# Score chunks 4 of two rounds split into halves, with VectorE making their high halves

**Trace summary.** The page is one execution under the profiler, slowest core; times in us unless marked ns, Lnnn a source line. Parts: engine busy times, 40 slices in busy tenths (PEclk is TensorE's granted clock), DMA queues, the critical chain, the costliest instruction groups (busy, mean ns, idle before and its releaser), DMA issues.

```text
span 1080.6 us, 13837 instructions
## 1 busy us (share of the span) xinstructions
PE 1074.6 (99%) x4872; PEld 901.2 (83%) x4872; DVE 817.7 (76%) x1249; ACT 577.6 (53%) x993; POOL 159.8 (15%) x164
## 2 busy tenths in 40 slices
PE   9999999999999999999999999999999999999998
PEld 8878878888888888888888888888888888899998
DVE  6898899986578876568777567777666877756877
ACT  8887665645464445455454455444545444545443
POOL 5341226410002210002210001121000111000000
PEclk9999999999999999999999999999999999999999
DMA  8724634354234334243332324333422443422430
GB/s 330 274 85 164 242 124 158 140 203 125 87 120 154 107 136 125 85 142 104 135 122 98 128 103 142 125 114 103 141 103 103 137 137 112 138 100 100 143 130 35
DMA packets 30437, 144.55 MB, mean 134 GB/s; under 512 B 3232, under 2 KB 4256, under 8 KB 30368
## 3 DMA queue, kind: packets, MB, share of 16 engines
q1 hardware_dynamic: 30368, 143.67, 38.2%
HBM read 119.14 MB, written 24.51 MB: 133 GB/s over the span
## 4 chain that ended last, share of the span: by engine, by line
PE 97%; ACT 1%; DMA 1%; DVE 0%; issue 0%; POOL 0%; SPq 0%; DVEq 0%; ACTq 0%
PE ps L1157 31%; PE ps L1161 31%; PE ps L1158 31%; PE ps L1188 2%; DMA kq<-in_kq_dram 1%; PE ps L1184 0%; PE ps L1185 0%; PE ps L1186 0%; PE ps L1165 0%; ACT vx L548 0%; POOL kq_split L433 0%; ACT raw L643 0%; PE ps L1232 0%; ACT w_in_hi L540 0%; PE ps L1236 0%
## 5 line engine op out<-in xcount | busy, mean ns | idle before, releaser
L1157 PE MATMUL ps<-yx,ring 128*128 128x512 f32 (+1 forms) x504 | 195.5, 388 | 0.3
L1161 PE MATMUL ps<-yx,ring 128*128 128x512 f32 (+1 forms) x504 | 194.3, 386 | 0.0
L1158 PE MATMUL ps<-yx,ring 128*128 128x512 f32 (+1 forms) x504 | 194.2, 385 | 0.0
L931 DVE TENSOR_TENSOR gp<-blocks,gp 128x512 fp32r<-128x512 f32 (+1 forms) x192 | 130.4, 680 | 73.1 <-ACT blocks L612 71.6
L630 ACT ACTIVATE gp<-second 128x512 fp32r<-128x512 f32 (+1 forms) x144 | 89.2, 624 | 175.9 <-DVE second L943 174.1
L606 ACT ACTIVATE gp<-blocks 128x512 fp32r<-128x512 f32 (+1 forms) x144 | 89.1, 619 | 130.7 <-DVE blocks L900 111.8
L1157 PE MATMUL ps<-gp,wo_hi 128*128 128x512 f32 (+1 forms) x384 | 148.0, 385 | 0.1
L1158 PE MATMUL ps<-gp,wo_lo 128*128 128x512 f32 (+1 forms) x384 | 147.9, 385 | 0.0
L1161 PE MATMUL ps<-gp,wo_hi 128*128 128x512 f32 (+1 forms) x384 | 147.8, 385 | 0.0
L888 DVE TENSOR_TENSOR u<-ps,s 128x512 f32<-128x512 f32 (+1 forms) x120 | 81.3, 678 | 83.3 <-PE ps L1161 83.2
L1157 PE MATMUL ps<-vx,ring 128*128 128x512 f32 (+1 forms) x336 | 130.2, 387 | 0.6 <-ACT blocks L612 0.3
(11 more groups left out here) (128 smaller groups left out, 1737.3 us busy)
## 6 DMA issues: line engine op xcount, KB each, us to landing
ring<-weight_slots SPq DMA_DIRECT2D x100, 896.0 KB, 4.6
weight_slots<-ring SPq DMA_DIRECT2D x20, 896.0 KB, 4.7
kq<-in_kq_dram SPq DMA_DIRECT2D x23, 512.0 KB, 5.1
v_raw<-in_v_dram SPq DMA_DIRECT2D x10, 512.0 KB, 4.8
out_dram<-second SPq DMA_DIRECT2D x5, 1024.0 KB, 8.3
piece<-in_w_out_dram SPq DMA_DIRECT2D x14, 256.0 KB, 3.5
w_in_raw<-in_w_in_dram SPq DMA_DIRECT2D x2, 1024.0 KB, 10.8
raw_gate<-in_w_gv_dram SPq DMA_DIRECT2D x6, 256.0 KB, 4.4
```

What stands on the lines that cost most here:

```text
L931: nc.vector.tensor_tensor(g_block(group, b, 1), block_tile(group, b), g_block(group, b, 0).bitcast(F32), ALU.subtract).then_inc(g_split, 1)
L1157: nc.tensor.matmul(acc, w_h, x_h, start=start, stop=False, skip_group_check=more)
L1158: nc.tensor.matmul(acc, w_l, x_h, start=False, stop=False, skip_group_check=more)
L1161: return nc.tensor.matmul(acc, w_h, x_l, start=False, stop=stop, skip_group_check=more)
```

**Timings so far.**

| what | value |
|---|---|
| time, median of 3 | 1084.35 us (1083.66 to 1084.74) |
| profiled execution, its own time | 1082.35 us |
| its span | 1080.6 us |
| PE busy | 1074.6 us (99%) |
| PEld busy | 901.2 us (83%) |
| DVE (VectorE) busy | 817.7 us (76%) |
| ACT (ScalarE) busy | 577.6 us (53%) |
| POOL (GpSimd) busy | 159.8 us (15%) |
| chain that ended last | PE 97%, ACT 1%, DMA 1% |

**Computes.**

```python
B, N, C = (1, 6016, 256)                       # q, k, v
qn = q / (np.linalg.norm(q, axis=1, keepdims=True) + 1e-06)
kn = k / (np.linalg.norm(k, axis=1, keepdims=True) + 1e-06)
s = kn.transpose(0, 2, 1) @ qn / tau           # 256 x 256, over N tokens
a = softmax(s)
x = v @ a
h = x @ w_in;  x = np.maximum(0.01 * h, h) @ w_out              # 256 -> 2048 -> 256
x = (sigmoid(x @ w_gate) * (x @ w_val)) @ w_out2                # 256 -> 1536 -> 256
```

**Change tried.** Slot 4 of rounds 1 and 2 becomes a chunk of halves. Its high half is made by VectorE (between its adds) instead of ScalarE, with a semaphore of its own, and its low half by GpSimd like the others. In those two rounds TensorE takes slot 3 ahead of slot 4. The halves no longer have a place per odd slot (three) but four places taken in turn in the order of use; whoever makes a high half waits until the chunk four before it in that order has been multiplied.

```diff
--- before.py
+++ after.py
@@ -153,8 +153,8 @@
         kq = at("kq", [KQ_SLOTS, CHUNK, 2 * C], F32, wo_at)
         sq = at("sq", [2, CHUNK, 2 * C], F32, wo_at + 4 * KQ_SLOTS * CHUNK * 2 * C)
         assert 4 * (KQ_SLOTS + 2) * CHUNK * 2 * C <= w2_at - wo_at
-        kq_split = at("kq_split", [KQ_SLOTS // 2, CHUNK, 4, C], F32R, raw_at)
-        assert 4 * KQ_SLOTS // 2 * CHUNK * 4 * C <= 4 * 8 * 8 * P
+        kq_split = at("kq_split", [4, CHUNK, 4, C], F32R, raw_at)
+        assert 4 * 4 * CHUNK * 4 * C <= 4 * 8 * 8 * P
         w_in_raw = at("w_in_raw", [CB, F1], F32, vx_at - 4 * CB * F1)
         assert vx_at - 4 * CB * F1 >= ring_at + 4 * 2 * 7 * P
         w_in_lo = at("w_in_lo", [CB, F1], F32R, w2_at)
@@ -193,8 +193,8 @@
         norm_sum, norm_mm, norm_root, att_step, e_done, eT_mm, eT_hi_done, eT_done = (
             sem(n) for n in ("norm_sum", "norm_mm", "norm_root", "att_step", "e_done", "eT_mm", "eT_hi_done",
                              "eT_done"))
-        kq_hi_done, kq_split_done, rq_mm, rq_copied = (
-            sem(n) for n in ("kq_hi_done", "kq_split_done", "rq_mm", "rq_copied"))
+        kq_hi_done, kq_hi_dve, kq_split_done, rq_mm, rq_copied = (
+            sem(n) for n in ("kq_hi_done", "kq_hi_dve", "kq_split_done", "rq_mm", "rq_copied"))
         w_in_hi_done, w_in_done = (sem(n) for n in ("w_in_hi_done", "w_in_done"))
         W_mm, W_copied = (sem(n) for n in ("W_mm", "W_copied"))
         RK = 3 + CB + 1
@@ -298,22 +298,37 @@
         O_BANKS = ((0, 0), (1, 0), (0, 1), (1, 1))
 
 
+        DVE_HIGH = (1, 2)
+
 
         SCORE_ORDER = [(0, 0), (0, 1), (0, 2), (0, 4), (0, 3)]
         for r in range(1, ROUNDS):
-            SCORE_ORDER += [(r, 0), (r - 1, 5), (r, 2), (r, 1), (r, 4), (r, 3)]
+            SCORE_ORDER += [(r, 0), (r - 1, 5), (r, 2), (r, 1)]
+            SCORE_ORDER += [(r, 3), (r, 4)] if r in DVE_HIGH else [(r, 4), (r, 3)]
         SCORE_ORDER += [(ROUNDS - 1, KQ_SLOTS - 1)]
 
         def split_chunk(r, slot):
-            return slot % 2 == 1 and (r, slot) not in ((0, 1), SCORE_ORDER[-1])
+            return (slot % 2 == 1 and (r, slot) not in ((0, 1), SCORE_ORDER[-1])) or (slot == 4 and r in DVE_HIGH)
 
         WHOLE_ORDER = [chunk for chunk in SCORE_ORDER if not split_chunk(*chunk)]
         SPLIT_ORDER = [chunk for chunk in SCORE_ORDER if split_chunk(*chunk)]
+
+        SPLIT_PLACES = 4
+        ACT_SPLITS = [chunk for chunk in SPLIT_ORDER if chunk[1] != 4]
+        DVE_SPLITS = [chunk for chunk in SPLIT_ORDER if chunk[1] == 4]
         assert SPLIT_ORDER == sorted(SPLIT_ORDER) and len(SCORE_ORDER) == CHUNKS
 
-        def raw_and_halves(slot, n):
+        def split_place(r, slot):
+            return kq_split[:, SPLIT_ORDER.index((r, slot)) % SPLIT_PLACES]
+
+        def split_place_free(engine, r, slot):
+            before = SPLIT_ORDER.index((r, slot)) - SPLIT_PLACES
+            if before >= 0:
+                engine.wait_ge(split_used, before + 1)
+
+        def raw_and_halves(r, slot, n):
             whole = kq[:, slot, 0:n, :].rearrange("p t (h c) -> p t h c", h=2)
-            halves = kq_split[:, slot // 2, 0:n]
+            halves = split_place(r, slot)[:, 0:n]
             return whole, halves[:, :, 1:3], halves[:, :, 0:4:3]
 
         @block.sync
@@ -427,8 +442,11 @@
                                     base=0, pattern=[[-1, P]], channel_multiplier=1).then_inc(consts, 1)
 
             def kq_lo(r, slot, n=CHUNK):
-                whole, hi, lo = raw_and_halves(slot, n)
-                pool.wait_ge(kq_hi_done, SPLIT_ORDER.index((r, slot)) + 1)
+                whole, hi, lo = raw_and_halves(r, slot, n)
+                if (r, slot) in DVE_SPLITS:
+                    pool.wait_ge(kq_hi_dve, DVE_SPLITS.index((r, slot)) + 1)
+                else:
+                    pool.wait_ge(kq_hi_done, ACT_SPLITS.index((r, slot)) + 1)
                 for t in range(n):
                     op = nc.gpsimd.tensor_tensor(lo[:, t], whole[:, t], hi[:, t].bitcast(F32), ALU.subtract)
                 op.then_inc(kq_split_done, 1)
@@ -520,10 +538,9 @@
             def square(r, slot, n=CHUNK):
                 c = r * KQ_SLOTS + slot
                 act.wait_ge(kq_in[slot], 16 * (r + 1))
-                if split_chunk(r, slot):
-                    if r > 0 and split_chunk(r - 1, slot):
-                        act.wait_ge(split_used, SPLIT_ORDER.index((r - 1, slot)) + 1)
-                    whole, hi, _ = raw_and_halves(slot, n)
+                if (r, slot) in ACT_SPLITS:
+                    split_place_free(act, r, slot)
+                    whole, hi, _ = raw_and_halves(r, slot, n)
                     nc.scalar.activation(hi, whole, ACT.Copy).then_inc(kq_hi_done, 1)
                 if r > 0 or slot >= 2:
                     act.wait_ge(summed, c - 1)
@@ -810,8 +827,16 @@
                 nc.vector.tensor_tensor(sq_sum[:, 0:n, :], sq_sum[:, 0:n, :], sq[:, slot % 2, 0:n, :],
                                         ALU.add).then_inc(summed, 1)
 
+            def kq_hi(r, slot):
+                whole, hi, _ = raw_and_halves(r, slot, CHUNK)
+                dve.wait_ge(kq_in[slot], 16 * (r + 1))
+                split_place_free(dve, r, slot)
+                nc.vector.tensor_copy(hi, whole).then_inc(kq_hi_dve, 1)
+
             for r in range(ROUNDS - 1):
                 for slot in range(KQ_SLOTS):
+                    if (r, slot) in DVE_SPLITS:
+                        kq_hi(r, slot)
                     add(r, slot)
             for slot in range(KQ_SLOTS - 1):
                 add(ROUNDS - 1, slot)
@@ -1179,7 +1204,7 @@
                     for c in range(CB):
                         score = ps[:, SCORE + c, 0:C]
                         if split:
-                            k_lo, k_hi, q_hi, q_lo = (kq_split[:, slot // 2, t, m, :] for m in range(4))
+                            k_lo, k_hi, q_hi, q_lo = (split_place(r, slot)[:, t, m, :] for m in range(4))
                             k_lo, k_hi = k_lo[:, c * P:(c + 1) * P], k_hi[:, c * P:(c + 1) * P]
                             nc.tensor.matmul(score, k_hi, q_hi, start=False, stop=False)
                             nc.tensor.matmul(score, k_hi, q_lo, start=False, stop=False)
```

**Outcome.** New time over old: 1.0015, so close to no change.

The change is slower by 0.15%, by the ratio: median 1085.39 us (1084.93 to 1087.86, 22 executions) against 1084.01 us (1083.39 to 1085.78, 22 executions) for the kernel before, ratio 1.0015, 95% interval 1.0009 to 1.0021. By the medians that is 1.4 us or 0.13% more; the ratio is not the quotient of the two medians, and lies a little above it. The slowdown is within 0.2%, with an interval that reaches just past it. Fourteen of the 22 executions of the changed kernel took 1084.93 to 1085.76 us and eight took 1086.18 to 1087.86, five of these with a mean granted clock of 0.997 or 0.998. The profiled execution took 1084.93 us, the least of the 22, and its span is 1083.1 us (before 1082.35 and 1080.6).

What follows compares the result with a forecast made beforehand. The prediction took TensorE to bound the score stage, with GpSimd nearly full; GpSimd's queue would make the norm's matmuls 2.2 to 2.9 us later, with nothing given back, so it expected 1086.8 us, range 1085.3 to 1088.6.

Steps and rivals of the forecast that it cites:

- GpSimd's queue: Score stage: GpSimd works in order, idles only 0.30 us per 2.54 us chunk, and each new chunk adds 2.54 us.
- wait 0.8 us for slot 3 of round 1: Round 1: the new order wants slot 3's low halves at about 20.7 us, but they end at 21.52.
- the copy would take 0.6 to 1.2 us: VectorE's copy of slot 4, from about 21.2 us: 1,024 columns from SBUF estimated at 0.6 to 1.2 us.
- GpSimd would start slot 4 at 21.8 to 22.4 us: Round 1: GpSimd starts slot 4 at about 21.8 to 22.4 us, behind VectorE's copy, then works without a gap.
- end five chunks later at 34.5 to 35.1: GpSimd's five chunks of 2.54 us, through slot 4 of round 2, end at 34.5 to 35.1 us.
- the norm's matmuls would start at 44.0 to 44.6 us: End of score stage: 9.5 us after TensorE gets slot 4 of round 2, instead of at about 41.7 us.
- Its delay of 2.2 to 2.9 us: End of score stage: the norm's matmuls start 2.2 to 2.9 us later than in the kernel before.
- VectorE's queue and the later loads: Score stage: two copies in VectorE's queue and later loads of freed slots stay just under the 2.2 to 2.9 us.
- the way from the stage to the time: Whole kernel: the stage's delay of 2.2 to 2.9 us passes fully into the time, giving 1086.8 us.
- nothing is given back behind it: After the score stage: TensorE is full, so none of the 2.2 to 2.9 us delay is recovered.
- a chance of 0.60 for more than 0.2% slower: Whole kernel: above 1086.5 us had chance 0.60, within 0.2% had 0.37, faster had 0.03.
- TensorE's saving: Score stage: two chunks of halves each save TensorE 0.30 us, 0.6 in all; 1083.8 us if nothing waited.

**Why the prediction was right on the mechanism and too high on the time.**

**The main cause of the loss is GpSimd's queue.** Each of the two new chunks of halves gives GpSimd 2.5 us more of subtractions where it had a gap of only 0.3 us per chunk. In the trace after the change, GpSimd works from 22.17 to 42.62 us without a gap, TensorE waits for it 0.75, 1.67 and 1.00 us, and the norm's matmuls start at 44.55 us instead of 41.65. The first of these waits comes from the new order, which asks for slot 3 earlier; it is 0.75 us also when GpSimd's new subtractions are cut to a few columns, and the other two are then gone. With that cut the start fell back to 43.00 us; what was left, by the chain of waits, was VectorE's adds behind the copies: TensorE waited 0.9 us for the sum of squares.

The times point the same way but are less sharp. On one chip, with only the new subtractions cut the kernel took 1083.26 us, 0.9983 of the kernel before (0.9969 to 0.9998); with only VectorE's copies cut 1084.19 us, 0.9995 (0.9986 to 1.0004); with both cut 1083.14 us. So with the copies gone the subtractions cost about 1 us (1084.19 - 1083.14), and with the subtractions gone the copies cost 0.1. Against the 1.0015 (1.0009 to 1.0021) of the change, measured in another comparison, each of the first two gains 1.3 to 2 us more than its earlier start explains, so how much of the measured 1.4 us each engine carries is not settled by the times.

**The steps inside the score stage held, nearly to the end of their ranges.** The prediction said that TensorE would wait 0.8 us for slot 3 of round 1 (0.75 measured), that the copy would take 0.6 to 1.2 us (1.04 and 1.17, partly by luck: 0.55 us is the copy itself, and the rest is a wait for a running subtraction of GpSimd, which the prediction did not have), that GpSimd would start slot 4 at 21.8 to 22.4 us (22.17) and end five chunks later at 34.5 to 35.1 (35.14, just past it), and that the norm's matmuls would start at 44.0 to 44.6 us (first weight load 44.55, first matmul 44.77). Its delay of 2.2 to 2.9 us (from its own terms 2.3 to 2.9) was 3.0 us at the first product with w_in.

**In the trace of the change VectorE's copy matters only through GpSimd.** The prediction put VectorE's queue and the later loads just under GpSimd's limit, and so they were: the sum of squares was ready at 43.67 us, 0.9 us ahead of TensorE, although the load of slot 5 of round 2 was issued 2.8 us later than before and ScalarE waited 1.72 us for it. With the copies cut to a few columns the start moved to 43.67 us, 0.88 us earlier, of which 0.47 us is GpSimd's earlier start and 0.40 us is the same five chunks taking 12.57 instead of 12.97 us. The second part is one subtraction that took 1.77 instead of 1.29 us, since the second copy ran until 31.47 us; during the first copy GpSimd had no further subtraction ready, so nothing was held up.

**The step that was mis-sized is the way from the stage to the time.** The prediction took the 2.2 to 2.9 us by which the stage ends later, added them to the median of 1084.35, and said that nothing is given back behind it: 1086.8 us, and a chance of 0.60 for more than 0.2% slower. The measured 1085.39 lies just inside the range of 1085.3 to 1088.6, by 0.1 us, and within 0.2%, to which the prediction gave 0.37. Two things were wrong with that step.

First, the trace of the kernel before was not typical of it. Its execution took 1082.35 us, under every timed execution of that kernel in the same comparison (1083.39 and up), while the changed kernel was profiled at the lowest of its own times, 1084.93. In the kernel before, ScalarE's queue is full and its last square, VectorE's sum and TensorE's last matmuls reach the norm within about 0.3 us of each other, so a load of k and q that comes late is paid in full. A second trace of the unchanged kernel shows it: one load came 1.21 us late, and the norm's matmuls started at 43.11 us. In the changed kernel the sum of squares had 0.9 us to spare, so a load that is late by less than that would be hidden behind GpSimd's queue. This is argued: its one trace shows no load that is late by chance. Over six traces of kernels with the old order (the kernel before twice, three places, four places in three runs) the start lies between 41.65 and 43.11 us with a median of 42.15; from there the loss in the stage is 44.55 - 42.15 = 2.4 us, with the fastest execution of the changed kernel set against a middle one of the others.

Second, something was given back after the stage. From the first product with w_in to the end the changed kernel took 1031.2 us, the first trace of the kernel before 1031.7. Of this, 0.3 us is a wait of TensorE for ScalarE near 927 us. Both traces of the kernel before have it, the kernels with three places and with four places and the shorter wait have it too, the one with four places alone does not in either trace, and none of the five traces with new chunks of halves has it. So TensorE was not quite full behind the stage. The same six traces with the old order took 1031.5 to 1033.9 us, median 1032.3, because in four of the six TensorE's pace was about 2% lower for 70 us or more behind 930 us, with the granted clock at 1.00. In the five traces with new chunks of halves it was lower only in the last 8 us or so, as in the first trace of the kernel before. This part is observed, not explained. Added up, 2.4 - 1.1 and 0.1 of small shifts in between give 1.4 us, the difference of the medians; but the spans of these traces differ by only 1.1 us (1083.1 against a median of 1082.0), so that the sum meets 1.4 is partly luck. The changed kernel's trace is of the fastest of its 22 executions, and eight of them took 1086.18 us or more, which no trace shows. Whether the slow pace is tied to the change or to chance is open.

**The four places.** The prediction gave them no price. Alone they took 0.9973 of the kernel before in one run (0.9961 to 0.9984) and 0.9993 in another (0.9983 to 1.0002); three places in turn took 0.9995 (0.9986 to 1.0004) and four places with the wait of three 0.9999 (0.9990 to 1.0009). Whether they bring anything is not settled. If they do, the measured 1.4 us is a larger loss of the halves less that gain.

**TensorE's saving.** The 0.6 us of shorter matmuls could hardly have come through: VectorE's sum of squares ended only at 40.91 + 0.69 = 41.60 us before the change, and TensorE already waited 0.32 us for it. From the timeline of the kernel before:

```profile
40.91 0.69 DVE L975 TENSOR_TENSOR asum<-ps,asum 128x512 f32<-128x512 f32 x1
```

With copies and subtractions both cut to a few columns the time was 0.9991 of before (0.9982 to 1.0001), which doesn't tell a gain from none.

**What to carry to other kernels.**

Before work is moved from the busiest engine to its helpers, count the gap that each helper has per step, not its share of the span: GpSimd was 15% busy over the kernel and 0.3 us short of full in this stage. A helper that takes its work in order and loses its gaps keeps its delay, as GpSimd did here from 22.17 us to its last subtraction. And where the expected difference is a few us in a thousand, see whether the traced execution lies near the median of the timed ones before its times are used as the base: here it was 1.7 us off, more than the effect.

**What the runs showed of the hardware.**

- VectorE's copy and GpSimd's subtractions took turns. All nine copies in the traces of the five kernels that have them began while a subtraction ran, and each ended a fixed time after it: 0.55 us for the five of 1,024 columns, 0.03 us for the four of 16. Three of them (us):

| kernel | columns | copy started | subtraction ended | copy ended | between the two ends |
|---|---|---|---|---|---|
| the change, first copy | 1,024 | 21.05 | 21.54 | 22.09 | 0.55 |
| the change, second copy | 1,024 | 30.30 | 30.92 | 31.47 | 0.55 |
| copies cut to a few columns | 16 | 21.10 | 21.59 | 21.62 | 0.03 |

So a recorded copy of 1.04 us is 0.49 us of waiting and 0.55 of work, and one of 0.51 us is nearly all waiting. In the other direction, the subtraction that began at 30.86 us took 1.77 us instead of 1.29 and ended 1.16 us after the copy that ran until 31.47. GpSimd's instructions after the change (min/median/max ns), and the group of the short copies:

```profile
L451 POOL TENSOR_TENSOR kq_split<-kq,kq_split x24: 1269/1294/1773, 10.5 to 41.3; 128x512 fp32r<-128x512 f32 x24
```

```profile
L834 DVE CAST kq_split<-kq 128x16 fp32r<-128x16 f32 x2 | 1.0, 514 | 0.0
```

The Trainium skill (GPSIMD Engine Reference, "8. Key points") says that GpSimd shares its SBUF interfaces with VectorE and contends with VectorE's instructions in a 2-port mode. The traces agree, with the numbers above.

- Counted from the end of the subtraction, a column of the copy costs (0.55 - 0.03) / 1008 = 0.52 ns, while VectorE's adds cost (1.23 - 0.69) / 512 = 1.05 ns a column. The Trainium skill (VectorE: DVE Perf Modes, "Mode 2×_2P — use both read ports for one tensor") says that a one-source copy within SBUF gives two results a cycle by reading through both ports. The slope agrees: a column of the copy costs half as much as one of the adds.
- TensorE's pace was about 2% lower in stretches of roughly 70 to 140 us between 930 us and the end, in four traces of eleven, with no idle time and a granted clock of 1.00 in the records (146 instead of 150 matmuls in 30 us). Its cause was not found.
